# GpSimd takes the dense units' low parts by pairs, and VectorE takes four of them in the first dense unit

**Trace summary.** One profiled execution on the slowest core, in us unless ns is written; L12 is line 12 of the kernel. 1 busy time (PEld: TensorE's weight loads), 2 busy tenths in 40 slices (PEclk: granted clock), 3 DMA queues, 4 the chain that ended last, 5 costly groups with the idle time before them and its releaser, 6 DMA issues.

```text
span 1003.5 us, 16781 instructions
## 1 busy us (share of the span) xinstructions
PE 980.5 (98%) x5600; PEld 943.7 (94%) x5600; DVE 715.1 (71%) x1186; ACT 561.4 (56%) x1268; POOL 756.7 (75%) x833
## 2 busy tenths in 40 slices
PE   5999999998999999999999999999999999999998
PEld 4999999998999999999999999999997998889987
DVE  6999999998665556657766555665677667876664
ACT  5989999997343333434434333243446665766653
POOL 4688999986247866679875786667989779897782
DMA  6644564410422112220242211222012221122301
GB/s 159 160 114 127 136 168 126 128 48 1 148 85 84 41 44 85 84 85 11 74 147 85 85 43 43 84 86 84 34 52 84 84 85 42 43 85 85 132 15 64
DMA packets 41653, 84.57 MB, mean 84 GB/s; under 512 B 4320, under 2 KB 7008, under 8 KB 41568
## 3 DMA queue, kind: packets, MB, share of 16 engines
q1 hardware_dynamic: 41248, 83.10, 27.3%
q10 hardware_dynamic: 320, 0.39, 0.1%
HBM read 63.79 MB, written 3.17 MB: 67 GB/s over the span
## 4 chain that ended last, share of the span: by engine, by line
PE 80%; POOL 9%; DVE 5%; issue 2%; ACT 2%; SPq 1%; DMA 0%; POOLq 0%; ACTq 0%; DVEq 0%
PE psum L708 38%; PE psum L677 31%; PE psum L784 4%; PE psum L771 3%; POOL w_lo L1223 2%; POOL probs L1327 2%; DVE probsT_lo L1000 2%; DVE row_negmax L991 2%; PE psum L757 2%; PE psum L759 2%; POOL h_lo L1249 1%; PE psum L736 1%; POOL w_lo L1244 1%; POOL kq_raw L1305 1%; ACT probs L1159 0%
## 5 line engine op out<-in xcount | busy, mean ns | idle before, releaser
L677 PE MATMUL psum<-x_hi,w_hi 128*128 128x384 f32 x672 | 225.6, 336 | 3.2 <-issue 2.5
L677 PE MATMUL psum<-x_hi,w_lo 128*128 128x384 f32 x672 | 224.7, 334 | 0.0
L677 PE MATMUL psum<-x_lo,w_hi 128*128 128x384 f32 x672 | 224.7, 334 | 0.0
L1223 POOL TENSOR_TENSOR w_lo<-w_sums,w_hi 128x256 fp32r<-128x256 f32 x192 | 150.6, 791 | 57.7 <-ACT w_hi L1052 57.6
L1223 POOL TENSOR_TENSOR w_lo<-w_raw,w_hi 128x256 fp32r<-128x256 f32 x144 | 117.0, 813 | 91.7 <-ACT w_hi L1052 91.7
L708 PE MATMUL psum<-h_lo,w_hi 128*128 128x384 f32 x512 | 171.1, 334 | 0.0
L708 PE MATMUL psum<-h_hi,w_lo 128*128 128x384 f32 x512 | 171.1, 334 | 0.0
L708 PE MATMUL psum<-h_hi,w_hi 128*128 128x384 f32 x512 | 171.1, 334 | 0.0
L1074 ACT ACTIVATE a_b<-psum 128x384 f32<-128x384 f32 x48 | 23.4, 488 | 204.1 <-PE psum L677 204.1
L677 PEld LDWEIGHTS psum<-x_hi,w_hi 128*128 128x128 f32 x672 | 126.2, 188 | 6.4 <-issue 6.0
L917 DVE TENSOR_TENSOR gated_tmp<-psum,gate 128x384 f32<-128x384 f32 x112 | 62.1, 556 | 92.6 <-PE psum L708 74.8
(11 more groups left out here) (103 smaller groups left out, 2179.2 us busy)
## 6 DMA issues: line engine op xcount, KB each, us to landing
w_raw<-in_w SPq DMA_DIRECT2D x30, 1024.0 KB, 5.2
w_raw<-in_w_in SPq DMA_DIRECT2D x8, 1024.0 KB, 5.0
w_raw<-in_w_out SPq DMA_DIRECT2D x8, 1024.0 KB, 5.2
v_raw<-in_v SPq DMA_DIRECT2D x16, 192.0 KB, 2.4
gate<-gate_dram SPq DMA_DIRECT2D x2, 1536.0 KB, 6.5
out<-x SPq DMA_DIRECT2D x12, 256.0 KB, 4.2
kq_raw<-in_kT SPq DMA_DIRECT2D x13, 192.0 KB, 3.2
kq_raw<-in_qT SPq DMA_DIRECT2D x13, 192.0 KB, 3.4
```

Source lines behind the costliest of these rows:

```text
L677: done = e.matmul(psum[:, bank, 0:HALF], left, right, start=t == 0 and n == 0, stop=t == HK - 1 and n == 2)
L1223: e.tensor_tensor(w1_lo[:, m, k, :, :], a_raw(m, k), w1_hi[:, m, k, :, :].bitcast(F32), ALU.subtract).then_inc(w1_low_done, 1)
```

**Starting point.**

- median of three runs: 1005.93 us (1005.88 to 1007.35)
- the profiled execution: 1005.26 us, its span 1003.5 us
- PE busy: 980.5 us (98%)
- DVE busy: 715.1 us (71%)
- ACT busy: 561.4 us (56%)
- POOL busy: 756.7 us (75%)
- L1249 POOL `h_lo` on the chain that ended last: 1% of the span
- L1223, L1244 POOL `w_lo` on that chain: 2% and 1%

**Computes.**

```python
x = _moe_ref(x=attention, ...)            # 1536 tokens x 512
h = x @ w_in                              # 512 x 2048
g = np.where(h >= 1, h, np.where(h <= -1, 0.0, (h + 1) ** 2 / 4))
return (g @ w_out).astype(np.float32)     # 2048 x 512
```

**Change tried.** In every dense unit GpSimd now makes the two tiles of `w2_lo` that pair `m` uses, then the four tiles of `h_lo` of that pair, and so on by pairs; before, it made all four tiles of `w2_lo` first (in the first dense unit two of them, then pair 0's `h_lo`, then the other two). In the first dense unit (unit 16) the four `h_lo` tiles of pair 0 are made by VectorE: tile 0 after the limit of tile 1, tiles 1 and 2 after the limit of tile 3, tile 3 after `C11` of pair 1. In every dense unit the sum `U2` of pair 1 moves ahead of the limit of pair 0's tile 3. A new semaphore counts VectorE's four tiles, and those that wait for `h_lo` look at it or at the old one.

```diff
+    def low_by_vector(s):
+        return s == EXPERT_UNITS
...
+        def g_low_made(at):
+            return (early_g_low, at + 1) if at < 4 else (g_low, at - 3)
...
+            def wait_hidden(s, m, n):
+                if UNITS[s][0] == "expert":
+                    e.wait_ge(hidden_low, tile_count(s, m, n))
+                else:
+                    e.wait_ge(*g_low_made(tile_count(s, m, n) - 1))
...
-                e.wait_ge(hidden_low if expert else g_low, tile_count(s, pair, 3 if half or pair == 0 else 2))
+                wait_hidden(s, pair, 3 if half or pair == 0 else 2)
...
+            def early_low_g(s, n):
+                e.wait_ge(g_high, tile_count(s, 0, n))
+                e.tensor_tensor(hidden_view(h_lo, 0, n), g_tmp[:, (tile_count(s, 0, n) - 1) % G_TMP, :],
+                                hidden_view(h_hi, 0, n).bitcast(F32), ALU.subtract).then_inc(early_g_low, 1)
...
                     if n == 3:
+                        if m == 0:
+
+                            combine(s, 1, U2)
                         limit(s, m, n)
...
                     for m in range(PAIRS):
-                        combine(s, m, U2)
+                        if m == 0 or kind == "expert":
+                            combine(s, m, U2)
                         combine(s, m, U3)
                         combine(s, m, C11)
+                        if m == 1 and low_by_vector(s):
+                            early_low_g(s, 3)
                         combine(s, m, U4)
                         combine(s, m, C22)
                         split_hidden(s, m, 0)
...
                         split_hidden(s, m, 2)
+                        if m == 0 and low_by_vector(s):
+                            early_low_g(s, 0)
                         split_hidden(s, m, 3)
+                        if m == 0 and low_by_vector(s):
+                            early_low_g(s, 1)
+                            early_low_g(s, 2)
...
-                    e.wait_ge(g_low, at - G_TMP + 1)
+                    e.wait_ge(*g_low_made(at - G_TMP))
...
-
-                    first_hidden_first = s == EXPERT_UNITS
-                    for n in range(MT):
-                        if n == MT // HK and first_hidden_first:
-                            for i in range(4):
-                                low_g(s, 0, i)
-                        low_second(s, n)
                     for m in range(PAIRS):
-                        for n in range(4):
-                            if kind == "ffn" and not (m == 0 and first_hidden_first):
+                        for n in range(MT // HK):
+                            low_second(s, MT // HK * m + n)
+                        if kind == "ffn" and not (m == 0 and low_by_vector(s)):
+                            for n in range(4):
                                 low_g(s, m, n)
```

More of the change, by code:

```diff
@@ L403, in build @@
         early_x_low = semaphore("early_x_low")
+        early_g_low = semaphore("early_g_low")
         projected = semaphore("projected")
@@ L692, in second @@
                 elif pair == 0 and g >= 4:
-                    e.wait_ge(hidden_low if expert else g_low, tile_count(s, 1, 3))
+                    wait_hidden(s, 1, 3)
                 bank = second_bank(s, g)
```

**Predicted.** TensorE was taken to bound the dense units, with at most about 2.3 us to win; a 4.0 us loss in the first, less 0.2 us elsewhere, took 1005.9 to 1009.7 us. Predicted 1009.6 us, range 1004.2 to 1010.6.

**Outcome.** The kernel needs nearly the same time, 0.19% more.

The changed kernel takes 1009.23 us (median of 12 runs, 1007.21 to 1010.05), the kernel before 1007.23 us beside it on the same chips (12 runs, 1005.59 to 1009.18). The ratio is 1.0019, with a 95% interval of 1.0011 to 1.0026: slower by 1.9 us, with an interval of 1.1 to 2.6.

The account below looks back on a forecast made before the run.

Parts of the forecast that it names:

- The main cause: First dense unit: VectorE's first subtraction, coming at about 755.3 us, is held until GpSimd's chain ends at about 762.5 us.
- When A22 would start: First dense unit, TensorE: product A22, which started at 759.47 us, waits for U3, which ends at 765.9 us.
- The loss in the first dense unit: A22 and S4 take 2.1 us, so line 708 starts at 768.0 to 768.1 us, not 764.07: 4.0 us lost.
- The gain in the other units: Other dense units, where GpSimd's work by pairs has slack: they give back about 0.2 us.
- The sum: Whole kernel: 1005.9 us before plus 3.8 us gives 1009.7 us.
- The way to the other side: GpSimd lets VectorE in between operations: 1003.8 us if almost at once, about 1005.7 with turns; faster overall given 0.13.

**Why the prediction was right or wrong.**

The forecast was 1009.6 us; its sum was 1005.9 + 4.0 - 0.2 = 1009.7, or 3.8 us over the time before. The change measures 1009.23 us, 1.9 us over the kernel before (1.1 to 2.6). The direction and the mechanism of the loss held. The size did not come out of the sum as it was written: two terms were mis-sized, in opposite directions.

**The main cause, right.** The forecast said that VectorE's first subtraction, with both operands in SBUF, would be held until GpSimd's back-to-back chain ends, and its queue with it. In the profile after that subtraction took 7.65 us and ended 0.43 us after the chain; TensorE waited 6.44 us for a sum behind it in VectorE's queue. With GpSimd made to pause ahead of its four tiles of `w2_lo`, the same subtraction took 2.73 us and the kernel 0.9974 of the time before; with the four subtractions back on GpSimd it took 0.9977. The whole change took 1.0019. So the held subtraction is what makes this change slower, by about 4.2 us against the same change without VectorE's part. The Trainium skill ("SBUF — State Buffer", sections "Who interferes with whom" and "Summary: rules for kernel authors") says that a Vector instruction with two SBUF inputs contends with a GpSimd instruction that reads SBUF, and that the second one to issue blocks until the first finishes. The trace agrees that it blocks, but the block lasted over eight GpSimd instructions, from 756.29 to 763.51 us, and not over one; seven of the eight began after VectorE's subtraction had.

**When A22 would start, right.** The forecast put it at 765.9 us, 19.2 us after the unit's first product at 746.74. It came 19.08 us after it (747.80 to 766.88).

**The loss in the first dense unit, too small.** The forecast added the time of the two products A22 and S4 behind that wait. "A22 and S4 take 2.1 us", and so "a loss of 4.0 us", was the step that failed: they took 3.98 us, and the loss was 5.73 us (23.06 against 17.33). After 6.44 us without a matmul TensorE's granted clock was 0.51 for these twelve matmuls, 0.32 us apart where before they came every 0.17. In the kernel before a wait of 2.28 us left the clock at 1.00. The forecast took the price of a matmul from a stretch at full clock.

**The gain in the other units, too small.** "The other units give back about 0.2 us" was the other step that failed; they gave 2.7 us. The forecast named only GpSimd's work by pairs there, and it took TensorE to run "without a pause" but for the one wait of 2.28 us. U2's move was weighed for the first unit alone, but it acts in all eight: before, U2 of pair 1 stood behind a limit that waits for ScalarE, U3 followed U2, and A22 found U3 late by about 0.33 us in each unit. The timelines before show it in the second dense unit. On VectorE the limit, U2 and U3 follow each other:

```profile
791.51 0.56 DVE L892 SCALAR_TENSOR_TENSOR g_tmp<-psum,g_tmp 128x384 f32<-128x384 f32 x1 [1.26 <-ACT g_tmp L1094]
791.98 0.55 DVE L880 TENSOR_TENSOR u<-psum,a_b 128x384 f32<-128x384 f32 x1
792.57 0.56 DVE L880 TENSOR_TENSOR u<-psum,u 128x384 f32<-128x384 f32 x1
```

On TensorE the last matmul of S1 and the first of A22 start 0.43 us apart, where others start 0.17 apart:

```profile
792.84 0.34 PE L677 MATMUL psum<-x_hi,w_lo 128*128 128x384 f32 x1
793.27 0.41 PE L677 MATMUL psum<-x_hi,w_hi 128*128 128x384 f32 x1
```

TensorE's idle times do not name it, because the pipelined matmuls leave almost none there. Seven times 0.33 us are 2.3 of the 2.7 us, and with U2's move alone the kernel before took 0.9968 of its time (0.9957 to 0.9979). The rest, about 0.35 us, is a second wait for GpSimd's `h_lo`, in the first dense unit of the second batch, which is gone in the changed kernel:

```profile
889.80 0.47 PE L708 MATMUL psum<-w_hi,h_hi 128*128 128x512 f32 x1 [0.19 <-POOL h_lo L1249]
```

**The sum.** The profiles give +5.73 - 2.74 = +2.99 us, where the forecast had +4.0 - 0.2. The runs give 1.1 to 2.6 us, a little less. The two errors, about 1.7 and 2.5 us, partly cancel. And the median came within 0.4 us of the forecast in part by luck of the starting point: the twelve runs of the kernel before have a median of 1007.23 us, 1.3 us above the three of them that the forecast started from (1005.93).

**The way to the other side, which did not come.** The forecast allowed, as the strongest way to a gain, that GpSimd lets VectorE in between two operations, as it had seen at one place of the trace before. For the new subtraction it did not, at any of the seven boundaries between operations in the held stretch, nor at the three in the kernel where GpSimd pauses. That place is no exception, though: in the trace before, VectorE's sums with two SBUF operands are let in that way in each of the six later dense units that make them, and among the dense units held only in the first. The forecast followed the one unit where the change puts its subtractions, and why that unit is different stays open.

**What to carry to other kernels.**

Before a VectorE operation with two SBUF operands is put into a stretch where GpSimd runs SBUF operations back to back, look in the trace for the longest time that such an operation took beside such a chain: here it was held until the chain's end, and everything behind it in VectorE's queue with it, so with a subtraction of about half a microsecond the unit lost 5.7 us. Both outcomes, held and let in, stand in one trace, so this is a risk to price and not a rule. Where a wait of TensorE comes out as long as the 6.44 us here, price the matmuls behind it at the lower clock too. And idle times do not show a pipelined engine's short gaps: count the start-to-start distances at each dependency, since 0.33 us in each of seven units was most of what this change gained, and was to be had without the rest.

**What was not expected of the hardware.**

VectorE is not always held to the end of GpSimd's chain. In the kernel before, in each of the six later dense units that make them, VectorE's sums of two SBUF operands took turns with GpSimd: none took more than 1.55 us, where one alone takes 0.68, and GpSimd's `h_lo` beside them took up to 1.6 us, where one undisturbed takes 1.0. In these units GpSimd had been idle for about 0.4 us, and the first sum began within 0.02 us of GpSimd's operation. The rows of VectorE and of GpSimd in the second dense unit:

```profile
799.19 2.97 DVE L832 TENSOR_TENSOR w_sums<-w_raw 128x512 f32<-128x512 f32 x2
```

```profile
799.17 2.43 POOL L1249 TENSOR_TENSOR h_lo<-g_tmp,h_hi 128x384 fp32r<-128x384 f32 x2 [0.42 <-ACT h_hi L1099]
```

That idle time is not what decides, or not alone. In the kernel where GpSimd pauses, two such sums came in the first dense unit while GpSimd ran `h_lo` without idle time, and here too the two engines took turns (VectorE's row, then GpSimd's):

```profile
766.84 2.54 DVE L847 TENSOR_TENSOR w_sums<-w_raw 128x512 f32<-128x512 f32 x2
```

```profile
766.39 5.28 POOL L1280 TENSOR_TENSOR h_lo<-g_tmp,h_hi 128x384 fp32r<-128x384 f32 x4
```

In the kernel before, four such operations of GpSimd took 3.98 us and the two sums beside them 5.47, in the same place of the program, the first sum held until GpSimd fell idle; here 5.28 and 2.54. In both kernels GpSimd came without idle time from a chain of `w2_lo` tiles. What decides between holding and taking turns was not tried and stays open.

The clock fell during an idle time of 6.44 us of TensorE and was back at 1.00 once the second layer ran; with idle times of 2.28, 2.56 and 1.52 us, in the kernel before, in the changed kernel with the low parts back on GpSimd and in the one where GpSimd pauses, it stayed at 1.00.
